# Scores and value products of two attention units at a time on TensorE from slot 14 on

## What was changed

`PAIRED` is unit 24, the one that starts in slot 14. In even slots from there, TensorE takes the scores of two units (`qk(); qk()`), in odd slots the value products of two (`pv(); pv()`), each between the halves of `up1`. The scores of an odd unit lie in the upper halves of the two banks, the value products in column 0 to 127 of the bank of the unit's parity. VectorE biases both units' scores in the even slot (the second after the reciprocals) and does two `low_x` in the odd one; ScalarE takes an odd unit's exponent ahead of `evac1`. The transposed probabilities get a second buffer in `o1[1]`. SyncE loads the squares of q and k one quarter a slot at the end of its slot, one slot earlier than before, and the tail's values nearer to the start of its slot.

```diff
--- before.py
+++ after.py
@@ -79,6 +79,12 @@
     return FIRST + u + 2 >= LATE
 
 
+
+
+assert (LATE - FIRST) % 2 == 0
+PAIRED = LATE - FIRST
+
+
 def scaled_early(u):
 
     return 0 <= FIRST + u < LATE
@@ -242,7 +246,8 @@
         bounds = [cols(8) for _ in range(2)]
         prob_rows = nc.dram_tensor("prob_rows", (2, P, 4 * P), fp32, kind="Internal").ap()
         squares = prob[:, 0, :, :].rearrange("p h c -> p (h c)")
-        probT_squares = probT[:, :, :, :].rearrange("p h j c -> p (h j c)").rearrange("p (a m) -> p a m", a=QUADS)
+        probT_squares = [probT[:, :, :, :].rearrange("p h j c -> p (h j c)").rearrange("p (a m) -> p a m", a=QUADS),
+                         o1[1].rearrange("p (a m) -> p a m", a=QUADS)]
         y_rows = nc.dram_tensor("y_rows", (TILES, P), fp32, kind="Internal").ap()
         y_all = final[:, 0:P]
         ones = final[:, 2 * P:4 * P]
@@ -261,7 +266,15 @@
         turn_bank = ps_o[0].rearrange("p (h j c) -> p h j c", h=2, j=2)
 
         def pv_bank(u):
-            return ps_a[:, 2 * P:3 * P] if valued_late(u) else ps_o[1][:, 0:P]
+            return (ps_a, ps_b)[u % 2][:, 0:P] if valued_late(u) else ps_o[1][:, 0:P]
+
+        def score_banks(u):
+
+            at = u % 2 * 2 * P if u >= PAIRED else 0
+            return [bank[:, at:at + 2 * P] for bank in (ps_a, ps_b)]
+
+        def o1_of(n):
+            return o1[n % 2 if n < LATE else 0]
 
         def q_bank(g):
             bank = ps_y[1] if 0 < g and FIRST + 4 * g <= 0 else ps_o[0]
@@ -363,10 +376,10 @@
 
             return (own(g) // P + len(places(g)) - 1 - j) % 2
 
-        def turned(g, h, j, mine):
-
-            c = 2 * h + chunk(g, j)
-            return probT_squares[:, mine, c * SQ:(c + 1) * SQ]
+        def turned(u, h, j, mine):
+
+            c = 2 * h + chunk(u // 4, j)
+            return probT_squares[u % 2][:, mine, c * SQ:(c + 1) * SQ]
 
         def score_of(u):
 
@@ -410,22 +423,21 @@
                 for src, dst in ((rows[0], q_in), (rows[1], k_in)):
                     load_rows(src, dst, *divmod(g, QB), qk_loaded)
 
-            def load_squares(g, part):
-
-
-                if part == 0 and g > EARLY:
+            def load_squares(g, n):
+
+
+                if n == 0 and g > EARLY:
                     sp.wait_ge(qT_ready, g)
                     sp.wait_ge(kT_ready, g)
-                elif part == 0:
+                elif n == 0:
                     sp.wait_ge(q_turned, g)
                     sp.wait_ge(k_turned, g)
-                for n in SQUARES_IN[part]:
-                    b, at = (g // QB, g % QB * P + n * SQ) if g < FULL else (batches(g)[n * SQ // TAIL], QB * P + n * SQ % TAIL)
-                    for src, dst in ((q, q_in), (k, k_in)):
-                        for a in range(QUADS):
-                            to = dst[a * SQ:(a + 1) * SQ].rearrange("r (p n c) -> r p n c", p=PAIRS, n=QUADS)[:, :, n]
-                            heads = src[b, :, at:at + SQ, a % 2 * SQ:(a % 2 + 1) * SQ].rearrange("(p h) r c -> h r p c", h=2)
-                            sp.dma_start(to, heads[a // 2]).then_inc(qk_loaded, 16)
+                b, at = (g // QB, g % QB * P + n * SQ) if g < FULL else (batches(g)[n * SQ // TAIL], QB * P + n * SQ % TAIL)
+                for src, dst in ((q, q_in), (k, k_in)):
+                    for a in range(QUADS):
+                        to = dst[a * SQ:(a + 1) * SQ].rearrange("r (p n c) -> r p n c", p=PAIRS, n=QUADS)[:, :, n]
+                        heads = src[b, :, at:at + SQ, a % 2 * SQ:(a % 2 + 1) * SQ].rearrange("(p h) r c -> h r p c", h=2)
+                        sp.dma_start(to, heads[a // 2]).then_inc(qk_loaded, 16)
 
             def load_v(g):
                 if g >= RING:
@@ -474,10 +486,12 @@
             def rows_from_dram(u):
 
                 sp.wait_ge(rows_out, 16 * (u - DIRECT + 1))
-                sp.wait_ge(pv_done, u)
+                if u == DIRECT:
+                    sp.wait_ge(g1_full, LATE)
+                sp.wait_ge(pv_done, u - 1)
                 left = prob_rows[u % 2].rearrange("(a c) (b m) -> b c a m", a=QUADS, b=QUADS)
                 for b in range(QUADS):
-                    sp.dma_start(probT_squares[b * SQ:(b + 1) * SQ], left[b]).then_inc(rows_back, 16)
+                    sp.dma_start(probT_squares[u % 2][b * SQ:(b + 1) * SQ], left[b]).then_inc(rows_back, 16)
 
             def peaks_to_dram(i):
                 sp.wait_ge(y_peaked, i + 1)
@@ -525,6 +539,9 @@
                     peaks_to_dram((s - Y_BOUNCE) // FS)
                 if DIRECT < u <= UNITS:
                     rows_from_dram(u - 1)
+                for g in range(FULL, BLOCKS):
+                    if FIRST + 4 * g + 1 == s:
+                        load_v_tail(g)
                 for key in AGAIN:
                     if SPLIT_AT[lows_done(*key) - 1] == s + 1:
                         load_piece_again(key)
@@ -542,12 +559,8 @@
                 for g in range(3, BLOCKS):
                     if FIRST + 4 * g - 5 == s and not late_block(g):
                         load_qk(g)
-                    if late_block(g) and 0 <= s - (FIRST + 4 * g - 4) < len(SQUARES_IN):
-                        load_squares(g, s - (FIRST + 4 * g - 4))
                     if g <= FULL and FIRST + 4 * g - (4 if FIRST + 4 * g - 3 <= LATE else 3) == s:
                         load_v(g)
-                    if g >= FULL and FIRST + 4 * g + 1 == s:
-                        load_v_tail(g)
                 if s == FIRST + 4 * FULL - 1:
                     tail_distances()
                 if FIRST + 1 <= s < FIRST + 5:
@@ -566,6 +579,9 @@
                         load_piece(3, n, raw[3, n])
                 if DIRECT < u < UNITS:
                     rows_to_dram(u)
+                for g in range(EARLY, BLOCKS):
+                    if 0 <= s - (FIRST + 4 * g - 5) < QUADS:
+                        load_squares(g, s - (FIRST + 4 * g - 5))
                 if (s - U2 - FS) % FS == 0 and 0 <= (s - U2 - FS) // FS < TILES:
                     store((s - U2 - FS) // FS, 0)
             sp.wait_ge(stored, 16 * (FULL + B))
@@ -720,12 +736,12 @@
                     if late_block(g):
                         pe.wait_ge(keys_kept, sum(EARLY <= n <= g for n in KEPT))
                 if u >= 1:
-                    pe.wait_ge(biased, u)
+                    pe.wait_ge(biased, u - u % 2 if u >= PAIRED else u)
                 if 0 < u + FIRST <= LATE:
                     pe.wait_ge(top_done, sum(at < u + FIRST for at in TOP_AT))
-                if u >= 3 and valued_late(u - 3):
+                if u > PAIRED and u % 2 == 0:
                     pe.wait_ge(x_ready, u - 2)
-                halves = [(slice(h * D, (h + 1) * D), (ps_a, ps_b)[h]) for h in range(2)]
+                halves = [(slice(h * D, (h + 1) * D), score_banks(u)[h]) for h in range(2)]
                 if g < FULL:
                     for half, bank in halves:
                         last = pe.matmul(bank[:, 0:nk], qT[half, p, :], kT[half, p, 0:nk], start=True, stop=True)
@@ -767,21 +783,22 @@
                     for slot in ([g % RING] if g < FULL else range(RING)):
                         pe.wait_ge(v_loaded[slot], 16 * loads(slot, g))
                 if valued_late(u):
-                    pe.wait_ge(biased, min(u + 2, UNITS))
-                if u >= 1:
+                    pe.wait_ge(biased, min(u - u % 2 + 4, UNITS))
+                    pe.wait_ge(x_ready, u - u % 2)
+                elif u >= 1:
                     pe.wait_ge(x_ready, u)
                 seen = places(g)
                 for j, slot in reversed(list(enumerate(seen))):
                     for h in range(2):
                         c, to = (2 * p + h) * D, pv_bank(u)[h * D:(h + 1) * D]
                         if slot is not None:
-                            parts = turned(g, h, j, slice(0, QUADS)) if turned_late(u) else probT[:, h, j, :]
+                            parts = turned(u, h, j, slice(0, QUADS)) if turned_late(u) else probT[:, h, j, :]
                             last = pe.matmul(to[:, 0:P], v_in[:, slot, c:c + D], parts,
                                              start=j == len(seen) - 1, stop=j == 0, skip_group_check=g >= FULL)
                             continue
                         for i in range(2):
                             mine, quads = slice(i * TAIL, (i + 1) * TAIL), slice(i * TAIL // SQ, (i + 1) * TAIL // SQ)
-                            last = pe.matmul(to[:, mine], v_in[:, kept_value(g, i), c:c + D], turned(g, h, j, quads),
+                            last = pe.matmul(to[:, mine], v_in[:, kept_value(g, i), c:c + D], turned(u, h, j, quads),
                                              start=False, stop=i == 1, skip_group_check=True)
                 last.then_inc(pv_done, 1)
 
@@ -947,10 +964,12 @@
                     prep_keys()
                 else:
                     up1(up, 0)
-                    if u - 2 < UNITS:
+                    if u % 2 == 0 and u < UNITS:
+                        qk()
```

(35 more changed lines are left out.)

## What the kernel has to compute

```python
scores = scale * np.matmul(q, k.transpose(0, 1, 3, 2))
mask = (rel >= 0) & (rel < window)              # window = 128
scores = np.where(mask, scores + bias[None], -1000000000.0)
scores = scores - np.max(scores, axis=-1, keepdims=True)
attn = np.exp(scores)
attn = attn / (np.sum(attn, axis=-1, keepdims=True) + 1e-09)
x = np.matmul(attn, v)                          # -> (2304, 512) tokens
h = x @ w_in; h2 = h * h; h3 = h2 * h
g = (a[0] + a[1]*h + a[2]*h2 + a[3]*h3) / (1.0 + |b[0]|*|h| + |b[1]|*h2 + 1e-6)
x = g @ w_out
h = x @ w_in2
out = np.where(h > 0.0, h, np.exp(np.minimum(h, 0.0)) - 1.0) @ w_out2
```

## The kernel as it stood

| | |
|---|---|
| time, median of 3 | 949.35 us (945.75 to 952.13) |
| the profiled execution's own time | 947.07 us |
| its span | 945.3 us |
| granted TensorE clock, mean | 0.991 of full speed |
| TensorE busy | 897.2 us (95%) |
| VectorE busy | 677.5 us (72%) |
| ScalarE busy | 576.9 us (61%) |
| GpSimd busy | 102.0 us (11%) |
| chain that ended last | PE 70%, DVE 14%, DMA 5%, issue 4% |

### One profiled run, no edit

The page is one execution under the profiler, slowest core; times in us unless marked ns, Lnnn a source line. Parts: engine busy times, 40 slices in busy tenths (PEclk is TensorE's granted clock), DMA queues, the critical chain, the costliest instruction groups (busy, mean ns, idle before and its releaser), DMA issues.

```text
span 945.3 us, 19540 instructions
## 1 busy us (share of the span) xinstructions
PE 897.2 (95%) x7420; PEld 679.5 (72%) x7420; DVE 677.5 (72%) x1453; ACT 576.9 (61%) x1127; POOL 102.0 (11%) x114
## 2 busy tenths in 40 slices
PE   6788988799989999999999999999998999999997
PEld 5477776677767777777777777777776777777664
DVE  5689879989786778687867786778675766664432
ACT  3697779777665656565656665666563655553342
POOL 1502321011010101010101010101010000000000
PEclk9799999999999999999999999999999999999999
DMA  9992540144322222223222223222213100000000
GB/s 265 288 280 71 133 101 18 45 121 120 83 68 79 67 63 69 80 62 72 66 73 74 60 68 80 66 60 70 77 58 77 46 24 1 4 12 12 1 23 23
DMA packets 159917, 72.39 MB, mean 77 GB/s; under 512 B 93840, under 2 KB 149712, under 8 KB 159824
## 3 DMA queue, kind: packets, MB, share of 16 engines
q1 hardware_dynamic: 159536, 71.14, 28.0%
q10 hardware_dynamic: 288, 0.00, 0.0%
HBM read 53.48 MB, written 17.57 MB: 75 GB/s over the span
## 4 chain that ended last, share of the span: by engine, by line
PE 70%; DVE 14%; DMA 5%; issue 4%; SPq 3%; ACT 2%; POOL 1%; ACTq 0%; DVEq 0%; POOLq 0%
PE psum L802 16%; PE psum L804 15%; PE psum L803 15%; PE psum L900 6%; PE psum L902 5%; PE psum L901 5%; DVE w_lo L1317 3%; PE psum L779 3%; PE psum L731 3%; DVE temps L1368 2%; DVE temps L1361 2%; DMA y_rows<-small 2%; DMA temps<-moe_w_in 1%; SPq L400 1%; DVE score L1247 1%
## 5 line engine op out<-in xcount | busy, mean ns | idle before, releaser
L802 PE MATMUL psum<-g,w_hi 128*128 128x256 f16 x576 | 157.7, 274 | 5.0 <-issue 2.6
L802 PE MATMUL psum<-x_hi,w_hi 128*128 128x256 f16 x576 | 158.6, 275 | 3.5 <-DVE x_lo L1286 2.5
L802 PE MATMUL psum<-late,w_hi 128*128 128x256 f16 x576 | 157.0, 273 | 1.3 <-DVE late L1432 0.8
L803 PE MATMUL psum<-x_lo,w_hi 128*128 128x256 f16 x576 | 157.9, 274 | 0.0
L804 PE MATMUL psum<-x_hi,w_lo 128*128 128x256 f16 x576 | 157.8, 274 | 0.0
L804 PE MATMUL psum<-g,w_lo 128*128 128x256 f16 x576 | 157.6, 274 | 0.0
L803 PE MATMUL psum<-g,w_hi 128*128 128x256 f16 x576 | 157.6, 274 | 0.0
L804 PE MATMUL psum<-late,w_lo 128*128 128x256 f16 x576 | 157.0, 273 | 0.0
L803 PE MATMUL psum<-late,w_hi 128*128 128x256 f16 x576 | 157.0, 273 | 0.0
L1054 ACT ACTIVATE temps<-psum,small 128x512 f32<-128x512 f32 x72 | 49.2, 684 | 106.9 <-PE psum L804 106.8
L900 PE MATMUL psum<-w_hi,late 128*128 128x512 f16 x288 | 109.3, 379 | 3.2 <-DVE final L1444 2.0
(11 more groups left out here) (149 smaller groups left out, 1822.8 us busy)
## 6 DMA issues: line engine op xcount, KB each, us to landing
prob_rows<-prob SPq DMA_DIRECT2D x49, 256.0 KB, 2.0
probT<-prob_rows SPq DMA_DIRECT2D x196, 64.0 KB
late<-moe_w_in SPq DMA_DIRECT2D x13, 512.0 KB, 5.7
v_in<-v SPq DMA_DIRECT2D x19, 256.0 KB, 3.1
out<-final SPq DMA_DIRECT2D x16, 256.0 KB, 2.0
late<-moe_w_out SPq DMA_DIRECT2D x7, 512.0 KB, 4.2
w_hi<-moe_w_out SPq DMA_DIRECT2D x6, 512.0 KB, 5.9
w_lo<-moe_w_out SPq DMA_DIRECT2D x6, 512.0 KB, 7.4
```

The source lines that it names most:

```text
L802: pe.matmul(out_ap, ws[0], ms[0], start=first, stop=False, skip_group_check=True)
L803: pe.matmul(out_ap, ws[0], ms[1], start=False, stop=False, skip_group_check=True)
```

## On the chip

Change in run time: -1.2%.

The changed kernel took 936.34 us (median of 6 runs, 935.81 to 937.15) against 949.38 us before (945.75 to 952.13): ratio 0.9876, 95% interval 0.9858 to 0.9894. Its profiled execution has a span of 934.0 us, 11.3 us less than the 945.3 us of before.

A forecast was written before the change was run, and what follows sets the result against it. The prediction took TensorE to bound the kernel from slot 14 on. 949.35 us less 8 us of attention work and 2 us of waits gave 939 to 940 us, stated as 939.5 us, range 934.0 to 946.0 us.

The forecast's parts named there:

- the main term: From slot 14 on, TensorE's own time for attention falls 0.33 us a pair, 8 us over 24 pairs.
- The step on changes of kind: In two TensorE slots, six changes become four: both `pv` to `qk` go, near 0.16 us each, 0.33 us a pair.
- The step on the two single waits: `pv` waits of 3.1 us for values and 2.5 us for probabilities shrink by 2 to 4 us of 5.6.
- my two reasons: Why `pv`'s waits shrink: first, even units get a slot more; second, the tail's values are asked for earlier.
- The step "I count nothing for new waits": On TensorE, new waits caused by any engine's new order were counted as nothing in the sum.
- the polynomial's and the exponent's slack: ScalarE idles 2.63 us before `evac1`, more than an odd exponent takes; VectorE's polynomial starts some 5 us before `up1` needs it.
- the way to slower that I had named: Double `pv` or later q/k quarter loads miss their slot: TensorE waits about 1 us in each of 24 pairs, 24 us.

## Review

### Why the prediction was right, and where its terms were off

I forecast 939.5 us (934.0 to 946.0), from 8 us of TensorE's work and 2 us of waits. The changed kernel took 936.34 us against 949.38 us before, a ratio of 0.9876; the direction, the main term and the range held.

**Main cause.** From slot 14 on TensorE is full, so its own work is the time. Before, a slot took one unit's value product and then another unit's scores; now it takes two of one kind. The visits to attention between fp16 matmuls are as many as before, one a slot, and so are the columns: what is gone is the change from value product to scores inside each. Two slots' attention came down from 2.64 to 2.28 us, 8 slots from 94.25 to 92.84 us, and all of attention from slot 14 on by 8.2 us of the 11.3 us between the two spans. The second cause is one wait of 3.1 us for values that went, with the low clock behind it 4.7 us. New waits in slots 14 to 23 took part of both back.

That it is the neighbour that counts, and not the new buffers or the slot of slack, one run shows: with everything of the change left in, but the second unit's scores and value product moved behind 12 fp16 matmuls, the kernel took 946.21 us against 938.34 us for the change beside it, and 8 slots took 94.64 us instead of 92.84 us. There a value product between fp16 matmuls takes 0.68 us, where two next to each other take 1.12 us; one unit's scores take 0.73 us, two 1.16 us. That run doubles the visits, so it isn't the kernel before with the change's buffers; no run put value product and scores in turn with the rest of the change left in.

**The step on changes of kind.** I put the saving on the two changes from value product to scores, 0.16 us each, 0.33 us a pair. The sum was right: 0.35 us a pair measured over 8 slots, and 8.2 us from slot 14 on, when attention's stretches are added up without their waits and without the low clock behind one of them. The place was not. A unit's scores take 0.64 us from first matmul to the fp16 matmul behind them, but add only 0.43 us when a second unit follows: leaving the scores costs 0.21 us, once a pair less. A value product is followed by scores after 0.59 us, by another value product after 0.49 us and by fp16 after 0.54 us as the pair's second: 0.15 us less a pair. Value products work on halves of the columns (128*64), scores on halves of the rows (64*128), fp16 on the whole array. The Trainium skill says in "TensorEngine Tiling (Array Packing)", section "Key Properties", that a change of the tiling mode drains TensorE. The trace agrees: at each of these changes TensorE's weight loads sit idle 0.17 to 0.33 us. Between attention and the dense layers the type changes too, fp32 against fp16, but the kernel before parts the two in slot 13, where the scores (tiling 64*128) are followed by an fp32 product with the identity on the whole array (128*128), and that one by fp16. Its weight loads:

```profile
168.32 0.30 PEld L731 LDWEIGHTS psum<-kT,qT 64*128 64x128 f32 x4 [0.17 <-issue]
168.95 0.42 PEld L693 LDWEIGHTS psum<-ident,q_in 128*128 128x128 f32 x4 [0.33 <-issue]
169.34 0.10 PEld L802 LDWEIGHTS psum<-g,w_hi 128*128 128x128 f16 x1
```

With the tiling changed and the type kept, the loads sit idle 0.33 us, and the scores take 0.63 us from start to start, where they take 0.64 us before fp16; with the type changed and the tiling kept there is no idle time. So the 0.21 us go with the tiling, not with the type.

**The step on the two single waits.** I took the wait for values (3.1 us) and for probabilities (2.5 us) to shrink by 2 to 4 us together, and put 2 us into the sum. Both went. The one for values was worth 4.7 us, since TensorE ran at a granted clock of 0.55 for 3.8 us after it; that clock term was missing from the sum. Of my two reasons for it the first held: with SyncE's order put back and the pairs kept the wait was gone, and with SyncE's order alone it stayed at 3.2 us. So the pairs removed it and not the earlier load: their value products of the tail's first units come a slot later.

**The step "I count nothing for new waits".** It was wrong in slots 14 to 23. There TensorE's attention got shorter too, but up to the first copy of an output tile only 0.3 us was gained, because a weight piece came later (ScalarE waited 4.78 us for it instead of 1.53 us) and TensorE waited 1.8 us for the polynomial behind it, with smaller waits of 1.4 us and less. A lower clock beside it cost nothing: from 172 to 178 us TensorE's granted clock was 0.72, where it had been 1.00 before, and its matmuls took 1.7 us longer, but it had to wait behind them in both kernels, and the matmul after that wait starts at 182.0 us against 182.1 us before. In the second measurement of the change the clock was 1.00 there; TensorE waited 2.7 us at 180.5 us, and ran the next 3.7 us at 0.55. TensorE's waits after 174 us fell only from 14.2 to 10.0 us, although 8.7 us of them went (3.3 us for probabilities, 3.1 us for values, 2.3 us for the low half of x). From slot 24 on it held: the polynomial's and the exponent's slack was there, and the way to slower that I had named, about 1 us of waiting in each of 24 pairs, did not come: attention's matmuls wait only once after slot 14, 0.7 us.

**The two misses had opposite signs.** The late waits and the clock behind them gave more than 2 us, and slots 14 to 23 gave some of it back; that a sum of 10 us came near the 11.3 us between the two spans is luck to that extent. Between the medians lie 13.0 us; by the interval of the ratio 10.1 to 13.5 us.

**What stays open.** SyncE's new order is not a gain by itself: put into the kernel before, it made that 0.5% slower (959.02 against 953.80 us), and the value product waited 9.9 us for probabilities in five slots. With the pairs it may help: 941.13 us without it, 938.34 us with it, each beside a kernel before that took the same time within 0.1%, but the intervals of the ratios (0.9852 to 0.9899, 0.9803 to 0.9854) meet, and the change itself came out at 0.9876 and at 0.9829 in two measurements. And with the two units apart the kernel is still 0.8% faster than before (946.21 against 953.11 us), though its 8 slots are no shorter. Those 6.9 us can't be TensorE's time for attention, which is longer there than before (2.82 against 2.64 us in two slots): in that measurement about half of the change's gain came from elsewhere. The waits that vanished explain some of it; how it divides was not measured.

### What to carry to other kernels

Where TensorE is full, count the changes between its tilings as well as its columns, both inside a visit to small matmuls and at its ends: take the gaps from start to start, and compare the gap behind a group with the one between two of the same kind. If the data's slack allows, put two units of one kind side by side. The slot of slack that this needs can also remove a single late load; here such a load cost its wait of 3.1 us and 1.5 us of lower clock behind it. Reordering a DMA queue should be measured by itself: the order that came with the pairs made the kernel without them slower.

### What the runs showed that I had not expected

- The cost of leaving depends on what is left: scores to fp16 0.21 us over scores to scores, value product to fp16 only 0.05 to 0.1 us over value product to value product.
- Loads of a few large blocks can hold SyncE's queue for long: the four loads of the last block's values kept it issuing for 5.5 us in the kernel before (717.7 to 723.2 us), 7.1 us after the change (708.1 to 715.2 us), and 5.7 to 9.4 us in the other six traces. Everything behind them in the queue waits; TensorE didn't wait there once the pairs were in.
- The change's ratio to the kernel before moved more between two measurements (0.9876 and 0.9829) than the two intervals allow, while 8 slots without a wait took 92.84 us in both traces.
